# Odd heads one chunk behind the even heads, and the keys' products first

**Trace summary.** One profiled execution on the slowest core, in us unless ns is written; L12 is line 12 of the kernel. 1 busy time (PEld: TensorE's weight loads), 2 busy tenths in 40 slices (PEclk: granted clock), 3 DMA queues, 4 the chain that ended last, 5 costly groups with the idle time before them and its releaser, 6 DMA issues.

```text
span 646.5 us, 20761 instructions
## 1 busy us (share of the span) xinstructions
PE 540.0 (84%) x8900; PEld 491.2 (76%) x8900; DVE 335.6 (52%) x489; ACT 297.8 (46%) x492; POOL 111.1 (17%) x178
## 2 busy tenths in 40 slices
PE   5526989998999999820199999999999689499998
PEld 4425888887888888710188999899899678499998
DVE  3472361005200000076179999999997246777772
ACT  2302313222222222241179999999997134333532
POOL 6347501210200000008301101110110330000000
PEclk8855555555555555555589999999999979699999
DMA  7668200000000000055537665555410230000201
GB/s 131 115 119 274 46 5 5 4 4 4 4 3 4 3 4 4 2 196 180 177 132 244 243 219 191 188 182 193 146 37 14 76 97 2 0 1 0 74 1 73
DMA packets 50672, 54.90 MB, mean 85 GB/s; under 512 B 30211, under 2 KB 43395, under 8 KB 50598
## 3 DMA queue, kind: packets, MB, share of 16 engines
q1 hardware_dynamic: 42918, 38.82, 19.4%
q0 software_dynamic: 5504, 14.56, 7.2%
q10 hardware_dynamic: 2176, 0.39, 0.4%
HBM read 76.16 MB, written 12.19 MB: 137 GB/s over the span
## 4 chain that ended last, share of the span: by engine, by line
PE 42%; DVE 3%; ACT 2%; issue 2%; DMA 1%; POOL 1%; POOLq 0%; DVEq 0%
PE ps L1405 4%; PE ps L1407 4%; PE ps L1406 4%; PE ps L1422 4%; PE ps L1424 4%; PE ps L1423 4%; PE ps L1671 2%; PE ps L1686 2%; PE ps L1685 2%; PE ps L1684 2%; PE ps L1672 2%; PE ps L1673 2%; PE ps L1414 2%; PE ps L1395 1%; DVE cv L1611 1%
## 5 line engine op out<-in xcount | busy, mean ns | idle before, releaser
L1363 DVE TENSOR_TENSOR w2l<-raw,w2h 128x768 fp32r<-128x768 f32 x76 | 67.7, 953 | 6.7 <-ACT w2h L1306 6.7
L1363 DVE TENSOR_TENSOR w1l<-raw,w1h 128x1024 fp32r<-128x1024 f32 x54 | 62.9, 1221 | 3.4 <-ACT w1h L1306 1.2
L1306 ACT CAST w2h<-raw 128x768 fp32r<-128x768 f32 x76 | 58.3, 852 | 0.7 <-DMA raw<-in_moe_w_dram 0.6
L1422 PE MATMUL ps<-w2h,hh 128*128 128x384 f32 x152 | 52.3, 344 | 1.8 <-DVE hl L1368 1.8
L1306 ACT CAST w1h<-raw 128x1024 fp32r<-128x1024 f32 x54 | 53.4, 1067 | 0.7 <-DMA raw<-in_moe_w_dram 0.7
L1424 PE MATMUL ps<-w2h,hl 128*128 128x384 f32 x152 | 50.8, 334 | 0.0
L1423 PE MATMUL ps<-w2l,hh 128*128 128x384 f32 x152 | 50.8, 334 | 0.0
L1405 PE MATMUL ps<-w1h,xh 128*128 128x512 f32 x114 | 47.5, 417 | 1.6 <-DVE xl L1355 1.6
L575 DVE SCALAR_TENSOR_TENSOR IZ<-ps,late_row,eye 128x512 f32<-128x512 f32 x6 | 4.5, 750 | 83.6 <-PE ps L669 83.6
L1407 PE MATMUL ps<-w1h,xl 128*128 128x512 f32 x114 | 45.8, 402 | 0.0
L1406 PE MATMUL ps<-w1l,xh 128*128 128x512 f32 x114 | 45.3, 397 | 0.0
(11 more groups left out here) (203 smaller groups left out, 1223.0 us busy)
## 6 DMA issues: line engine op xcount, KB each, us to landing
raw<-in_moe_w_dram SPq DMA_DIRECT2D x57, 512.0 KB
raw<-in_moe_w_dram SPq DMA_DIRECT2D x76, 384.0 KB
x_sorted<-zeros SPq DMA_DIRECT2D x1, 3648.0 KB, 15.2
x_all<-x_sorted POOLq DMA_DIRECT2D x19, 192.0 KB, 2.8
y_sorted<-x_all POOLq DMA_DIRECT2D x19, 192.0 KB, 2.2
q_nat<-in_q_dram SPq DMA_DIRECT2D x48, 48.0 KB, 2.5
v_nat<-in_v_dram POOLq DMA_DIRECT2D x48, 48.0 KB, 2.7
out_dram<-res SPq DMA_DIRECT2D x12, 192.0 KB, 1.9
```

The costliest lines, as they stand in the source:

```text
L1306: act.copy(hi(par), raw).then_inc(s_wh, 1)
L1363: dve.tensor_tensor(lo(par), raw, hi(par).bitcast(F32), ALU.subtract).then_inc(s_wl, 1)
L1422: pe.matmul(psY[par], hh[:, i, c], w2h[:, par, f], start=(f == 0), stop=False)
```

**Old kernel.**

| what | value |
|---|---|
| median of three executions | 653.52 us |
| the profiled execution: its own time, and the span of its trace | 648.1 us, 646.5 us |
| TensorE busy in the span | 540.0 us (84%), 8900 records |
| VectorE, ScalarE, GpSimd busy | 335.6, 297.8, 111.1 us |
| first product after the substitution (`z16`) | starts at 42.2 us |
| state updates (`add_state`) | start at 60.8 to 263.0 us |
| idle of TensorE before `z16`, waiting for VectorE's `Dm` | 13.3 us, once |
| mean granted TensorE clock, whole span | 0.749 |

**Reference program.**

```python
batch, n_heads, seq, head_dim = (2, 8, 768, 48)          # q, k, v; beta has no head_dim
k_n = k / (np.linalg.norm(k, axis=-1, keepdims=True) + 1e-06)
state = np.zeros((B, H, D, D))
for t in range(S):
    y[:, :, t] = einsum('bhd,bhde->bhe', q[:, :, t], state)
    v_old = einsum('bhde,bhd->bhe', state, k_n[:, :, t])
    state = state + beta[:, :, t] * outer(k_n[:, :, t], v[:, :, t] - v_old)
x = y as (B, S, H * D)
x = moe(x)      # per token: router, expert of 384 -> 1024 -> 384, relu between
x = conv(x)     # 384 -> 1024, convolution over 3 tokens, gate, 1024 -> 384
```

**Change tried.** The odd heads work one chunk behind the even heads. A tick `tau` does chunk `tau` of the even heads and chunk `tau - 1` of the odd heads, so there are 25 ticks for 24 chunks, and in each tick the even heads are on two quads and the odd heads on the other two. Products are issued with the two kinds of heads in turn. `w` of a tick lies in one bank with all 128 partitions and is copied in one piece; the output has a bank of its own and is copied a tick later. The order of the sets in a step is another. At the front the keys of the first four steps are transposed into four banks, their products with keys come first, and those with queries follow once the keys' part is masked. Forty 128 by 128 by 128 fp32 products on zeros (`warm(WARM)`) are added ahead of the first `z16`. Waits and buffer counts follow the new order (some are left out below).

```diff
-    NQ, NKB, NR, NS = 3, 3, 8, 4
+    NQ, NKB, NR, NS = 3, 3, 8, 2
     FRONT = 6
+    WARM = 40
     HW = NP * D
     NCH = SUB * NSTEP
+    NTICK = NCH + R - 1
...
-        w_sb = sb("w_sb", [P, 2, H, D])
+        w_sb = sb("w_sb", [P, 2, NP, D])
...
-        BS, BW, BG, BK, BQ = 0, 2, 4, 6, 7
+        BS, BW, BY, BG, BK, BQ = 0, 2, 3, 4, 6, 7
+        FIRST_K = (BK, BQ, BW, BY)
+        def turn_bank(n, kind):
+            if n < len(FIRST_K):
+                return FIRST_K[n]
+            return (BW + kind) if n == FRONT - 1 else (BK + kind)
+
+        def parts(tau):
+
+            for r in range(R):
+                if 0 <= tau - r < NCH:
+                    n, h = divmod(tau - r, SUB)
+                    yield r, h, n, n // GS, n % GS
+
+        def ahead(tau):
+            return min(tau, NCH - 1) // (SUB * GS)
...
-            def w_copy(j):
-                n, h = divmod(j, SUB)
-                if j:
-                    act.wait_ge(s_wp, j)
+            def w_copy(tau):
+                if tau:
+                    act.wait_ge(s_wp, tau)
                 else:
                     act.wait_ge(s_xv, 1)
-                act.copy(w_sb[half[h], n % 2].rearrange("p (m r) d -> p r m d", r=R),
-                         ps[half[h], BW:BW + R, 0:HW].rearrange("p r (m d) -> p r m d", m=NP)).then_inc(s_w, 1)
-
-            def s_copy(j):
-                act.wait_ge(s_sp, j + 1)
-                act.copy(su[:, (j + 1) % NS].rearrange("p b m d -> p b (m d)"),
+                act.copy(w_sb[:, tau % 2].rearrange("p m d -> p (m d)"), bank[BW][:, 0:HW]).then_inc(s_w, 1)
+
+            def s_copy(tau):
+                act.wait_ge(s_sp, tau + 1)
+                act.copy(su[:, (tau + 1) % NS].rearrange("p b m d -> p b (m d)"),
                          ps[:, BS:BS + B, 0:HW]).then_inc(s_st, 1)
 
-            def out_copy(j):
-                n, h = divmod(j, SUB)
-                act.wait_ge(s_op, j + 1)
-                act.copy(x_all[half[h], n].rearrange("p (m r d) -> p r m d", r=R, d=D),
-                         ps[half[h], BW:BW + R, 0:HW].rearrange("p r (m d) -> p r m d", m=NP)).then_inc(s_x, 1)
+            def out_copy(c):
+
+                n, h = divmod(c, SUB)
+                act.wait_ge(s_op, c + 2)
+                act.copy(x_all[half[h], n], bank[BY][half[h], 0:DM]).then_inc(s_x, 1)
...
+            def products(n, c0=0, c1=2):
+
                 g, st = divmod(n, GS)
-                pe.wait_ge(s_kc, n + 1)
-                pe.wait_ge(s_qc, n + 1)
+                if c0 == 0:
+                    pe.wait_ge(s_kc, n + 1)
+                if c1 == 2:
+                    pe.wait_ge(s_qc, n + 1)
                 for m in range(NP):
                     for r in range(R):
                         for i in range(NBLK):
-                            c0 = (st * NP + m) * 2 * BLK
-                            o = pe.matmul(bank[pair(g) + r][quad[i], c0:c0 + 2 * BLK], kq[row[r], n % NR, 0, m, quad[i]],
-                                          kq[row[r], n % NR, :, m, quad[i]], start=True, stop=True)
-                o.then_inc(s_gr, 1)
+                            f = (st * NP + m) * 2 * BLK
+                            o = pe.matmul(bank[pair(g) + r][quad[i], f + c0 * BLK:f + c1 * BLK],
+                                          kq[row[r], n % NR, 0, m, quad[i]], kq[row[r], n % NR, c0:c1, m, quad[i]],
+                                          start=True, stop=True)
+                return o
+
+            def both_products(n):
+
+                products(n).then_inc(s_gk, 1)
...
+            def x_values(tau):
+                pe.wait_ge(s_xc, ahead(tau) + 1)
+                pe.wait_ge(s_vh, ahead(tau) + 1)
+                if tau:
+                    pe.wait_ge(s_w, tau)
                 for m in range(NP):
-                    for r in range(R):
-                        for b in range(B):
+                    for b in range(B):
+                        for r, h, n, g, st in parts(tau):
                             u, i = st * H + 2 * m + r, h * B + b
-                            o = pe.matmul(bank[BW + r][quad[i], m * D:(m + 1) * D], X[quad[i], g % 2, u],
-                                          v_nat[quad[i], g, u], start=(m == 0), stop=(j == 0), skip_group_check=True)
+                            o = pe.matmul(bank[BW][quad[i], m * D:(m + 1) * D], X[quad[i], g % 2, u],
+                                          v_nat[quad[i], g, u], start=(m == 0), stop=(tau == r), skip_group_check=True)
                 o.then_inc(s_xv, 1)
 
-            def read_state(j):
-                n, h = divmod(j, SUB)
-                pe.wait_ge(s_tc, n + 1)
-                pe.wait_ge(s_st, j)
+            def read_state(tau):
+                pe.wait_ge(s_tc, tau // SUB + 1)
+                pe.wait_ge(s_st, tau)
                 for m in range(NP):
-                    for r in range(R):
-                        for b in range(B):
-                            o = pe.matmul(bank[BW + r][quad[h * B + b], m * D:(m + 1) * D], TKT[row[r], n % 2, b, h, m],
-                                          su[row[r], j % NS, b, m], start=False, stop=True, skip_group_check=True)
+                    for b in range(B):
+                        for r, h, n, g, st in parts(tau):
+                            if tau > r:
+                                o = pe.matmul(bank[BW][quad[h * B + b], m * D:(m + 1) * D],
+                                              TKT[row[r], tau // SUB % 2, b, tau % SUB, m],
+                                              su[row[r], tau % NS, b, m], start=False, stop=True, skip_group_check=True)
                 o.then_inc(s_wp, 1)
...
+            def add_state(tau):
+                pe.wait_ge(s_kb, ahead(tau) + 1)
+                pe.wait_ge(s_w, tau + 1)
                 for m in range(NP):
-                    for r in range(R):
-                        for b in range(B):
+                    for b in range(B):
+                        for r, h, n, g, st in parts(tau):
                             i = h * B + b
                             o = pe.matmul(bank[BS + b][row[r], m * D:(m + 1) * D], kb[quad[i], g % NKB, st * H + 2 * m + r],
-                                          w_sb[quad[i], n % 2, 2 * m + r], start=(j == 0 and m == 0), stop=True,
+                                          w_sb[quad[i], tau % 2, m], start=(tau == r and m == 0), stop=True,
                                           skip_group_check=True)
                 o.then_inc(s_sp, 1)
...
+            def out(tau):
+
+                if tau >= 2:
+                    pe.wait_ge(s_x, tau - 1)
                 for m in range(NP):
-                    for r in range(R):
-                        for b in range(B):
-                            i = h * B + b
-                            o = pe.matmul(bank[BW + r][quad[i], m * D:(m + 1) * D], KQ[quad[i], g, st * H + 2 * m + r],
-                                          w_sb[quad[i], n % 2, 2 * m + r], start=(j == 0 and m == 0), stop=True,
+                    for b in range(B):
+                        for r, h, n, g, st in parts(tau):
+                            if tau > r:
+                                i, c = h * B + b, 2 * m + r
+                                pe.matmul(bank[BY][quad[i], c * D:(c + 1) * D], kq[row[r], n % NR, 1, m, quad[i]],
+                                          su[row[r], tau % NS, b, m], start=(r == 0 and m == 0), stop=False,
+                                          skip_group_check=True)
+                pe.wait_ge(s_w, tau + 1)
+                pe.wait_ge(s_gK, ahead(tau) + 1)
+                for m in range(NP):
+                    for b in range(B):
+                        for r, h, n, g, st in parts(tau):
+                            i, c = h * B + b, 2 * m + r
+                            o = pe.matmul(bank[BY][quad[i], c * D:(c + 1) * D], KQ[quad[i], g, st * H + c],
+                                          w_sb[quad[i], tau % 2, m], start=(tau == 0 and m == 0), stop=True,
                                           skip_group_check=True)
                 o.then_inc(s_op, 1)
...
-            for n in range(FRONT):
-                if n:
-                    pe.wait_ge(s_kc, n)
+            for n in range(4):
                 turn_k(n)
-                if n:
-                    pe.wait_ge(s_qc, n)
+            pe.wait_ge(s_bc, 1)
+            for n in range(4):
+                products(n, 0, 1).then_inc(s_gk, 1)
                 turn_q(n)
-                if n == 2:
-                    pe.wait_ge(s_bc, 1)
-                if 1 <= n <= 4:
-                    products(n - 1)
-            pe.wait_ge(s_kc, FRONT)
+            for n in range(4):
+                pe.wait_ge(s_gM, n // GS + 1)
+                products(n, 1, 2).then_inc(s_gq, 1)
+            for n in range(4, FRONT):
+                turn_k(n)
+                turn_q(n)
+            pe.wait_ge(s_kc, FRONT - 1)
+            warm(WARM)
             z16(0)
             pe.wait_ge(s_qc, FRONT)
```

(183 more changed lines are left out.)

25 lines of the change are left out of this document (7 added, 18 removed).

**Outcome.** Run time went down by 3.3%.

The changed kernel took 632.12 us (median of four; 629.52 to 632.90) against 653.19 us for the kernel before: ratio 0.967 with a 95% interval of 0.964 to 0.971, 21 us less. Five further executions on another chip gave 0.965 (0.962 to 0.967). The profiled execution has a span of 631.1 us. The profiled execution of the kernel before took 648.1 us, 5 us under the median of the timed ones, so the two spans in the table differ by 15 us and not by 21.

The account below looks back on a forecast made before the run. The prediction took TensorE, almost never idle, as the bound, through the cost of its sets of small products and its clock. Half clock summed to about 634 us; full clock, 83 us less with the front near even, gave 568 us, range 548 to 637.

Parts of the forecast that it names:

- 653.5 - 83: Whole kernel: full clock shrinks a step from 16.9 to about 10 us, 83 us less, which contains the sets' 30.
- 12 steps of 10 us: Recurrence: at full clock a step of 16.9 us would shrink to about 10 us, with the copies' waits.
- With four quads in every set the clock is held: Recurrence: four quads in every set and a warm start hold full clock, called more likely than not; 83 us less.
- Two sets on four positions, 0.62 us less each, 30 us: Recurrence: X-times-v and KQ sets on four positions save about 0.62 us each, 48 sets, 30 us less.
- Waits for the copy of w in even ticks, 6 us: Recurrence, even ticks: the state update directly follows the state read and waits for w, about 0.5 us times 12.
- Warming costs 17 us and ends near 45: Front: 40 warming products at 0.43 us, begun near 27 us; first substitution products near 45 instead of 42.2, 3 us lost.
- 8.3 us freed where 7 were expected: Front: keys' products no longer wait behind the third group's queries, freeing some 7 us of substitution.
- the half-clock sum: Whole kernel at half clock: 653.5 - 30 + 2 + 6 + 3 = about 634 us.

**Why the gain was 21 us and not 85.**

The changed kernel took 632.1 us against 653.2. The forecast was 568 us (its own terms, 653.5 - 83, give 570.5); its sum for a clock that stays at 1.2 GHz was 634 us. The direction was right, the size was not. The step that failed is the one from 634 to 568: that with four quads in every set the clock is held at 2.4 GHz and a step of the recurrence (two chunks of 32 tokens, all its small products) shrinks from 16.9 to about 10 us. Measured were 16.0 us. (The 64 and 58 "products" that it compared are records, two to a product; the comparison stands.)

**The main cause.** The recurrence is straight code, and TensorE's instructions come in blocks of 256 (16 KB), one in about 3.45 us at best. In a kernel of nothing but small products, those on four quads and 16 columns wide took 1.90 us of work per block and then stood still for 1.56 us; the same count of products on four quads, 48 columns wide, in a loop over 32 of them, never stood still. Between the first and the last state update both kernels took 48 blocks. 48 x 3.45 = 166 us, estimated, is about the least that the recurrence can take at any clock (158 us with 3.3 us, the shortest distance between two blocks in the traces of the two kernels). The forecast had 12 steps of 10 us, 120 us. Measured were 191.4 us, against 202.2 before: TensorE's own work in the recurrence fell by 33.7 us (190.5 to 156.8), and its idle time rose by 23.1 us (11.3 to 34.4), of which 21.3 us name no releaser. Sixteen products per tick that do next to nothing but are 64 instructions made the changed kernel 22.6 us slower and the kernel before 13.8. In the changed kernel they made the recurrence 17.5 us longer, with only 8 us more work in it.

Of the 25 us between 166 and 191.4 one stop of 5.9 us stood behind a transfer of 3.6 MB of zeros: with that cut into 19 pieces the recurrence took 184.8 us. In other stretches, as from 153 to 169 us, TensorE never stopped, since transposes and logits kept it busy for longer than a block takes to come. The rest is not accounted for.

The Trainium skill, "Runtime: NRT & Kernel Launch", section "Instruction fetch mechanics", says that instructions are refilled in 16 KiB blocks of 256, and that the fetch is hidden because dispatch is slower. The 16 KB packets and the 256 agree; the second half doesn't: with 1.90 us of small products per block the engine stood still for 1.56 us, so the fetch was not hidden.

**"With four quads in every set the clock is held."** It was not held: 27.3 us of the 191.4 ran at full clock, where the kernel before had none. In the kernel of small products alone, four quads with 192 columns and no stops rose to 2.4 GHz and stayed there, and two quads, busy all the time, stayed at 1.2; four quads with 48 columns kept full clock through stops of 1.7 to 2.4 us when they had it from the start, and four with 16 columns never got it. So the number of quads alone does not settle it, and why the changed kernel had full clock so rarely is open. More clock could not have brought the forecast either: alone, blocks of products on four quads with 48 columns came 3.45 us apart at half clock and 3.45 to 4.0 us apart at full. A clock held throughout the recurrence was seen in no run; by the estimates of 166 and 158 us it could have brought 25 to 33 us at most, not the 53 that the forecast had for it beyond the cheaper sets.

**"Two sets on four positions, 0.62 us less each, 30 us."** The size of the sets was right, even low: from start to start the KQ set went from 1.42 to 0.65 us and X times v from 1.42 to 0.78, 34 us in 24 chunks. What was missing in the sum is the time given back as waits for instructions. With the front equal, the lag and its order of sets took 34 us off TensorE's work and only 13.8 us off the recurrence. How much comes back depends on how near the blocks are to their limit: in the kernel before, narrowing the KQ products to 16 of 48 columns (the rest of that term left out) took 10.6 us off the work and 8.8 us off the recurrence.

**"Waits for the copy of w in even ticks, 6 us."** The wait was sized right and counted wrong. TensorE waited twice for w, 0.5 us each (total us, times, longest):

```profile
PE ps L761 <- ACT w_sb L429: 1.1, 2, 0.5
```

The waits stand at 95.5 and 129.8 us, in steps 2 and 4. In the ten other even ticks the state update does not follow the state read directly, as the diff shows: transposes (step 0), `z16` (every odd step but the last) or logits (from step 6 on) stand between.

**"Warming costs 17 us and ends near 45."** Mis-sized. The price of 0.43 us was read at 7 us, where 6 products took 2.56 us; the forty took 10.06 us, 0.25 each, four fifths of it at a granted clock of 1.00, and `z16` started at 40.9 us, 1.3 us earlier than before. They still held it back by 7 us, since it can start at 33.9 without them. VectorE's substitution ended at 33.75 us instead of 42.08: 8.3 us freed where 7 were expected. The new front alone, without warming and without the lag, made the kernel 8.8 us faster.

**Why the half-clock sum came out near the truth.** By luck in part, 634 against 632: some 21 us of waits for instructions were missing in it, but also the cheaper warming, the larger saving per set and the ten waits for w that never came. It had no term for instructions.

**What could have been seen before.** In the kernel before one 16 KB packet of instructions came every 4.0 us (median), and TensorE already stopped for "issue" in the middle of sets, 11 us within the recurrence. At 4.0 us per block and 3.3 as the shortest distance in that trace, there was room to shorten the recurrence by some 15 to 20%, not by 40%.

Open are what sets the 3.45 us; why the clock rose so rarely; and why twelve warming products gave 624.3 us and none 628.0, though their recurrences (191.0 and 191.4 us), their starts and their profiled executions (626.0 and 626.6 us) are alike.

**What to carry to other kernels.**

Where TensorE runs straight code of small products, count instructions as well as columns: load and product of fp32 are four instructions, and 256 of them took 3.3 us or more in these kernels, whatever they computed. Work taken out of a block buys nothing once the block takes less than that. A short loop went past the limit in a kernel of small products alone (16 instead of 27 ns a record); in this kernel neither a loop nor fewer, larger products were tried. The sign is idle time inside a set, with no releaser, some 127 product records apart or a multiple of that. A large transfer issued meanwhile (3.6 MB of zeros) lengthened one such stop to 5.9 us, against 1.8 us with the transfer in pieces: with that and twelve warming products, as many as VectorE's wait has room for, the kernel took 620.5 us, ratio 0.952 to the kernel before.

**What the runs showed of the hardware that was not expected.**

- Straight code stopped for instructions every 128 products' records, 3.45 us apart at least in the kernel of small products alone and 3.3 us in the kernels before and after; a loop of 32 products (128 instructions) ran 960 records without a stop.
- At full clock, 48 columns on four quads took 1.56 us per 128 records, 12 ns each, between stops. The Trainium skill, "TensorE: Matmul & The Clock Gate", section "Wait — 56ns, not 53.3ns?", gives 25 ns as the least from start to start; the trace disagrees for products on different tile positions.
- On four quads full clock, once granted, was kept over 20 us in which TensorE was busy for only 8.4 us, while two quads, busy for 15.0 of 15 us at half clock, did not get it.
